# The mixture's seven block products in two PSUM chains of another order, with each sum ahead of its product

### What is the reference?

```python
def _moe2_ref(x, w_gate, w1, w2):
    N, D = x.shape                      # 2304, 512
    E = w_gate.shape[1]                 # 8 experts, F = 1024
    logits = x @ w_gate
    P = np.exp(logits - logits.max())
    for _ in range(8):
        P /= P.sum(1, keepdims=True) + 1e-09
        P /= P.sum(0, keepdims=True) + 1e-09
        P *= N / E
    out = np.zeros((N, D), dtype=np.float32)
    for e in range(E):
        h = np.maximum(x @ w1[e], 0.0)
        ye = h @ w2[e]
        out += P[:, e:e + 1] * ye
    return out

def reference(q, k, v, moe_w_in, moe_w_out, moe_s, moe_b, moe2_w_gate, moe2_w1, moe2_w2):
    x = attention(q, k, v)              # softmax within chunks of 64
    x = (s * np.maximum(x @ w_in, 0) ** 2 + b) @ w_out
    return _moe2_ref(x, w_gate, w1, w2)
```

### Which lines change?

The products are assigned to the two PSUM chains in another order. Before, VectorE made five additions a period (two of them gave U2 and U3, which the chain in `bb` and another addition went on with) and ScalarE one copy. After, bank `a` is one chain through products 0, 2, 4 and 6, tapped between them by a ScalarE copy (P1, U2), a VectorE addition (C22) and at last by the ReLU (C12), and bank `bb` holds products 1 and 3, then product 5 alone; ScalarE copies three tiles and VectorE makes three additions (C21, C22, C11). Sum n of the period before now stands ahead of product n instead of behind it, so that a period ends with products 5 and 6 in a row, and begins with a sum. The blocks come in the order C21, C22, C11, C12; the low part of C12 is made straight from PSUM. The small gate steps on TensorE move from ahead of product 6 to behind it, and VectorE's reading of their results moves behind the low part of C12. C11 has one buffer for both parities in place of two. The loads of x and the folds of the start follow the new order.

```diff
-WEIGHT_OF = (B11, T2, B21, T3, T1, T4, B22)
-PRODUCT_OF_STEP = (0, 2, None, 5, 4, 1, 6, 3)
+WEIGHT_OF = (B11, T3, T2, T4, T1, B21, B22)
+PRODUCT_OF_STEP = (0, 5, None, 3, 4, 2, 6, 1)
...
+            load_x_first(0, 2)
             load_x_first(0, 3)
-            load_x_first(0, 4)
             for step in (4, 5, 6, 7):
                 put_out(1, step)
             sp.wait_ge(fold_ready, 2 * STEPS)
-            load_x_first(0, 2)
+            load_x_first(0, 4)
             load_pair_dn(0, 1)
...
-            return ({"c21": 2, "c12": 3}, {"p1": 4, "c11": 5, "c22": 6, "c12": 7}, {}, {})[p]
+            return ({"c22": 2, "c12": 3}, {"p1": 4, "u2": 5, "c22": 6, "c12": 7}, {}, {})[p]
...
@@ -741,7 +740,7 @@
                 if n == 0:
                     if pt == 0:
                         pe.wait_ge(pair_dn_ready, pair_no(pe_, pp) + 1)
-                    pe.wait_ge(block_ready, 4 * g + 3)
+                    pe.wait_ge(block_ready, 4 * g + 2)
                 if n == 3:
                     pe.wait_ge(block_ready, 4 * g + 4)
...
-                        h = [c11(pp % 2, x) if s_ else c12(x) for x in range(2)]
+                        h = [c11(x) if s_ else c12(x) for x in range(2)]
...
-            def small_before_p3(e, t, p):
+            def small_at_end(e, t, p):
 
                 if not first_expert(e):
                     return
                 g = period_no(e, t, p)
                 if g >= 2:
-                    pe.wait_ge(c21_made, g + 1)
+                    pe.wait_ge(c11_made, g + 1)
...
+                between(e, t, p, 0)
                 if t == 0:
                     pe.wait_ge(pair_ready, 2 * pair_no(e, p) + 2)
                 if at_start:
                     pe.wait_ge(relu_made, FC * DENSE * TILES)
                 else:
-                    pe.wait_ge(c21_made, g)
+                    pe.wait_ge(c11_made, g)
                 small_read(e, t, p)
                 product(e, t, p, 0, a, True, False)
                 if at_start:
                     logits(TILES - 2)
-                between(e, t, p, 0)
+                between(e, t, p, 1)
                 if not at_start:
-                    pe.wait_ge(c12_made, g)
+                    pe.wait_ge(block_ready, 4 * g)
                 product(e, t, p, 1, bb, True, False)
-                between(e, t, p, 1)
+                between(e, t, p, 2)
                 pe.wait_ge(p1_made, g + 1)
-                product(e, t, p, 2, a, False, True)
+                product(e, t, p, 2, a, False, False)
                 if at_start:
                     turn_logits(TILES - 2)
-                between(e, t, p, 2)
                 if after_start:
                     logits(TILES - 1)
-                pe.wait_ge(u2_made, g + 1)
-                product(e, t, p, 3, bb, False, False)
                 between(e, t, p, 3)
+                pe.wait_ge(p7_made, g + 1)
+                product(e, t, p, 3, bb, False, True)
                 if after_start:
                     turn_logits(TILES - 1)
-                pe.wait_ge(block_ready, 4 * g + 1)
-                product(e, t, p, 4, a, True, False)
                 between(e, t, p, 4)
-                pe.wait_ge(u3_made, g + 1)
-                product(e, t, p, 5, bb, False, True)
+                pe.wait_ge(u2_made, g + 1)
+                product(e, t, p, 4, a, False, False)
                 between(e, t, p, 5)
-                small_before_p3(e, t, p)
+                pe.wait_ge(c21_made, g + 1)
+                product(e, t, p, 5, bb, True, True)
                 pe.wait_ge(c22_made, g + 1)
                 product(e, t, p, 6, a, False, True)
+                small_at_end(e, t, p)
...
-                a = bank_a(p)
+                a, bb = bank_a(p), bank_b(p)
                 up_due, dn_due = pair_up_due(e, t, p), pair_dn_due(e, t, p)
                 folds = fold_steps_mixture(e, t, p)
                 act.wait_ge(product_done, PRODUCTS * g + 1)
                 if not at_start:
                     act.wait_ge(block_ready, 4 * g - 1)
-                nc.scalar.activation(p1_or_c21[:, :], a, ACT.Copy).then_inc(p1_made, 1)
+                nc.scalar.activation(p1_or_c11[:, :], a, ACT.Copy).then_inc(p1_made, 1)
                 if at_start:
                     take_logits(TILES - 2)
                 if "p1" in folds:
                     fold_hi(2, folds["p1"])
                 if up_due:
                     pair_up_hi(*up_due, 0)
+                act.wait_ge(product_done, PRODUCTS * g + 2)
+                nc.scalar.activation(p7_or_c22[:, :], bb, ACT.Copy).then_inc(p7_made, 1)
                 act.wait_ge(product_done, PRODUCTS * g + 3)
-                if at_start:
-                    act.wait_ge(hid_ready, FC * DENSE * TILES)
-                nc.scalar.activation(c11(p % 2, 0), a, ACT.Relu).then_inc(block_hi_made, 1)
+                nc.scalar.activation(u2_or_c21[:, :], a, ACT.Copy).then_inc(u2_made, 1)
                 if first_expert(e) and t == 0 and p == 1:
                     take_logits(TILES - 1)
                 if up_due:
                     pair_up_hi(*up_due, 1)
-                if "c11" in folds:
-                    fold_hi(2, folds["c11"])
+                if "u2" in folds:
+                    fold_hi(2, folds["u2"])
+                act.wait_ge(c21_made, g + 1)
+                nc.scalar.activation(c21(0), u2_or_c21[:, :], ACT.Relu).then_inc(block_hi_made, 1)
+                if "c21" in folds:
+                    fold_hi(2, folds["c21"])
                 act.wait_ge(c22_made, g + 1)
-                nc.scalar.activation(c22(0), u3_or_c22[:, :], ACT.Relu).then_inc(block_hi_made, 1)
+                nc.scalar.activation(c22(0), p7_or_c22[:, :], ACT.Relu).then_inc(block_hi_made, 1)
                 if "c22" in folds:
                     fold_hi(2, folds["c22"])
                 if dn_due:
                     pair_dn_hi(*dn_due)
-                act.wait_ge(c21_made, g + 1)
-                nc.scalar.activation(c21(0), p1_or_c21[:, :], ACT.Relu).then_inc(block_hi_made, 1)
-                if "c21" in folds:
-                    fold_hi(2, folds["c21"])
-                act.wait_ge(c12_made, g + 1)
-                nc.scalar.activation(c12(0), u2_or_c12[:, :], ACT.Relu).then_inc(block_hi_made, 1)
+                act.wait_ge(c11_made, g + 1)
+                if not at_start:
+                    act.wait_ge(sum_done, SUMS * g)
+                nc.scalar.activation(c11(0), p1_or_c11[:, :], ACT.Relu).then_inc(block_hi_made, 1)
+                act.wait_ge(product_done, PRODUCTS * g + 7)
+                nc.scalar.activation(c12(0), a, ACT.Relu).then_inc(block_hi_made, 1)
                 if "c12" in folds:
...
                     fold_mix(2, 4)
-                if not at_start:
-                    dve.wait_ge(block_ready, 4 * g)
-                dve.wait_ge(p1_made, g + 1)
-                dve.wait_ge(product_done, PRODUCTS * g + 2)
-                nc.vector.tensor_tensor(u2_or_c12[:, :], bb, p1_or_c21[:, :], ALU.add).then_inc(u2_made, 1)
                 take(0)
                 if folding:
                     fold_lo(2, 4)
                 if up_due:
                     pair_up_lo(*up_due, 0)
-                dve.wait_ge(block_hi_made, 4 * g + 1)
-                rest(c11(p % 2, 0), c11(p % 2, 1), a).then_inc(block_ready, 1)
                 take(1)
-                if at_start:
-                    take_gate(TILES - 2)
                 if folding:
                     fold_mix(2, 5)
-                dve.wait_ge(product_done, PRODUCTS * g + 4)
-                nc.vector.tensor_tensor(u3_or_c22[:, :], bb, p1_or_c21[:, :], ALU.add).then_inc(u3_made, 1)
                 take(2)
                 if at_start:
                     take_dense(DENSE - 1, TILES - 1, 0)
+                    take_gate(TILES - 2)
                 if folding:
                     fold_lo(2, 5)
                     fold_mix(2, 6)
                 if up_due and not at_start:
                     pair_up_lo(*up_due, 1)
-                dve.wait_ge(product_done, PRODUCTS * g + 5)
-                dve.wait_ge(u3_made, g + 1)
-                nc.vector.tensor_tensor(u3_or_c22[:, :], a, u3_or_c22[:, :], ALU.add).then_inc(c22_made, 1)
+                dve.wait_ge(u2_made, g + 1)
+                dve.wait_ge(product_done, PRODUCTS * g + 4)
+                nc.vector.tensor_tensor(u2_or_c21[:, :], bb, u2_or_c21[:, :], ALU.add).then_inc(c21_made, 1)
+                take(3)
                 if at_start:
                     take_dense(DENSE - 1, TILES - 1, 1)
-                dve.wait_ge(block_hi_made, 4 * g + 2)
-                rest(c22(0), c22(1), u3_or_c22[:, :]).then_inc(block_ready, 1)
+                dve.wait_ge(block_hi_made, 4 * g + 1)
+                rest(c21(0), c21(1), u2_or_c21[:, :]).then_inc(block_ready, 1)
+                dve.wait_ge(p7_made, g + 1)
+                dve.wait_ge(product_done, PRODUCTS * g + 5)
```

(29 more changed lines are left out.)

### What did one profiled run look like?

One profiled execution on the slowest core, in us unless ns is written; L12 is line 12 of the kernel. 1 busy time (PEld: TensorE's weight loads), 2 busy tenths in 40 slices (PEclk: granted clock), 3 DMA queues, 4 the chain that ended last, 5 costly groups with the idle time before them and its releaser, 6 DMA issues.

```text
span 2001.6 us, 26486 instructions
## 1 busy us (share of the span) xinstructions
PE 1977.7 (99%) x11101; PEld 1803.0 (90%) x11101; DVE 1007.8 (50%) x1741; ACT 514.6 (26%) x912; POOL 0.8 (0%) x7
## 2 busy tenths in 40 slices
PE   6999999999999999999999999999999999999999
PEld 6999999998889888988889888898888988889888
DVE  6555554456655644654365345445543554365333
ACT  4333342343311211221132112211211221132111
POOL 0000000000000000000000000000000000000000
PEclk9999999999999999999999999999999999999999
DMA  5121120144513442143331334213442143331340
GB/s 180 64 64 48 38 85 1 64 153 179 206 44 113 153 142 82 61 142 132 111 112 64 131 121 153 88 56 120 153 142 81 61 143 132 111 112 63 142 142 32
DMA packets 60150, 211.18 MB, mean 106 GB/s; under 512 B 6144, under 2 KB 6144, under 8 KB 60032
## 3 DMA queue, kind: packets, MB, share of 16 engines
q1 hardware_dynamic: 60032, 209.49, 30.2%
HBM read 188.24 MB, written 21.23 MB: 105 GB/s over the span
## 4 chain that ended last, share of the span: by engine, by line
PE 96%; DVE 2%; ACT 1%; DMA 1%; issue 0%; SPq 0%; ACTq 0%; DVEq 0%
PE ps L768 40%; PE ps L727 35%; PE ps L621 9%; PE ps L639 9%; PE ps L581 1%; PE ps L560 1%; PE ps L659 0%; DMA attention<-in_k 0%; PE ps L567 0%; DVE relu L1341 0%; DVE stage L1261 0%; DMA x<-in_w_out 0%; ACT stage L977 0%; DVE folded L1252 0%; SPq L276 0%
## 5 line engine op out<-in xcount | busy, mean ns | idle before, releaser
L768 PE MATMUL ps<-w_dn_hi,hid_lo 128*128 128x512 f32 x1008 | 400.2, 397 | 0.0
L768 PE MATMUL ps<-w_dn_lo,hid_hi 128*128 128x512 f32 x1008 | 398.4, 395 | 0.0
L727 PE MATMUL ps<-xe,w_pair_hi 128*128 128x384 f32 x1536 | 392.3, 336 | 0.0
L768 PE MATMUL ps<-w_dn_hi,hid_hi 128*128 128x512 f32 x1008 | 391.9, 389 | 0.0
L727 PEld LDWEIGHTS ps<-xe,w_pair_hi 128*128 128x128 f32 x1536 | 282.1, 188 | 33.4
L727 PE MATMUL ps<-xf,w_pair_hi 128*128 128x384 f32 x1152 | 293.9, 336 | 3.8 <-issue 2.2
L727 PE MATMUL ps<-xe,w_pair_lo 128*128 128x384 f32 x768 | 256.6, 334 | 0.0
L727 PEld LDWEIGHTS ps<-xf,w_pair_hi 128*128 128x128 f32 x1152 | 210.7, 188 | 22.2 <-issue 2.7
L768 PEld LDWEIGHTS ps<-w_dn_hi,hid_lo 128*128 128x128 f32 x1008 | 188.8, 187 | 40.3
L768 PEld LDWEIGHTS ps<-w_dn_hi,hid_hi 128*128 128x128 f32 x1008 | 189.3, 188 | 20.6
L768 PEld LDWEIGHTS ps<-w_dn_lo,hid_hi 128*128 128x128 f32 x1008 | 188.9, 187 | 20.5
(11 more groups left out here) (133 smaller groups left out, 2311.6 us busy)
## 6 DMA issues: line engine op xcount, KB each, us to landing
xe<-folded_out SPq DMA_DIRECT2D x96, 768.0 KB, 4.4
xf<-folded_out SPq DMA_DIRECT2D x72, 768.0 KB, 4.4
raw_up<-in_w SPq DMA_DIRECT2D x32, 512.0 KB, 4.6
raw_dn<-in_w SPq DMA_DIRECT2D x32, 512.0 KB, 3.9
folded_out<-stage SPq DMA_DIRECT2D x21, 768.0 KB, 4.0
out<-x_or_acc SPq DMA_DIRECT2D x18, 256.0 KB, 2.0
attention<-in_q SPq DMA_DIRECT2D x17, 256.0 KB, 2.7
attention<-in_k SPq DMA_DIRECT2D x17, 256.0 KB, 3.6
```

The lines of the kernel that those rows point to most:

```text
L727: last = nc.tensor.matmul(bank, w_pair[p][w][:, WEIGHT_OF[idx], c * P:(c + 1) * P], x_of(idx)[:, x, c * TILE:(c + 1) * TILE], start=(begin ...
L768: last = nc.tensor.matmul(ps[:, 2 + kk, :], h[x][:, cols_of], w_dn[w][:, 2 * pp + s_, :], start=(pp == 0 and s_ == 0 and m == 0), stop=(pp ...
```

### How fast was the old version?

| | before |
|---|---|
| median time of 3 runs | 2006.38 us (2004.37 to 2006.98) |
| time of the profiled execution | 2003.79 us |
| its span in the profile | 2001.6 us |
| TensorE matmul busy (PE) | 1977.7 us, 99% of the span |
| TensorE weight load busy (PEld) | 1803.0 us, 90% |
| VectorE busy (DVE) | 1007.8 us, 50% |
| ScalarE busy (ACT) | 514.6 us, 26% |
| granted TensorE clock, mean | 0.998 of full speed |
| the chain of waits that ends last | PE 96%, DVE 2%, ACT 1%, DMA 1% |

### What was expected?

TensorE was taken to bound the mixture. Gate-step stalls (2 to 5 us) and the start (1 to 2 us), less some of 3.8 us of old waits, gave about +1.5 us net: 2008 us, range 2004 to 2013.

### Did it help?

The edit hardly moved the run time (+0.18%).

The changed kernel takes 2007.43 us (median of 22 runs) where the kernel before, in 22 runs, takes 2003.3 us: ratio 1.0018, 95% interval 1.0013 to 1.0024. By that ratio it is slower by about 3.6 us, 0.18% (4.1 us between the two medians). (The first three runs of before, 2006.38 us, lay high for it.)

The account below looks back on a forecast made before the run.

Parts of the forecast that it names:

- TensorE bounds, and the engines' work does not count: Mixture: TensorE waits only 3.8 us in 1.5 ms; two VectorE additions fewer and two ScalarE copies more a period cost nothing.
- Steady periods stay full: Mixture's steady periods: TensorE gets no new waits, since every matmul stays and the other engines have slack.
- the tightest new need: C22's low part, for the sum opening the next period: 3.46 us available from product 4's end, 1.7 us needed.
- the slower side's price: If C22's low part came late: some 50 periods with 0.3 us each, time near 2020 us; slower had chance 0.32.
- The gate steps lose their margin: Ten periods' ends: columns read too late for product 0, stalls 0.1 to 0.4 us, about 1 with weight splits; 2 to 5 us.
- the forecast's first term: Gate steps' read: 0.2 us, first part of 0.2 + 0.59 + 0.48 + 0.16 = 1.4 us after the next sum begins.
- The start: Start of the mixture: folds ahead of C12's low part may cost 1 to 2 us.
- the 3.8 us of old waits: TensorE's waits before, 2.2 us on issue and 1.6 us on an early VectorE addition; some of it returns.
- The net: Whole kernel: gate stalls and start costs, less some returned old waits, give about +1.5 us.

### Why was the prediction right, and where it was not?

**Main cause.** The changed kernel is 0.18% slower (about 3.6 us) because each sum now stands ahead of its product and the gate steps behind the last one, which brings some needs of TensorE closer behind the products that VectorE's work starts from, and in the first expert VectorE isn't ready. With the down weights split and the gate logits taken earlier, the first 18 periods (from ScalarE's first copy in one to its first copy in another) took 287.30 us in place of 290.73, so 3.43 us of the loss were theirs; with the gate results read earlier too they took 285.64, so 1.66 us were those. The time followed: the ratio to the kernel before went from 1.0018 (1.0013 to 1.0024) to 1.0008 (0.9999 to 1.0018) to 0.9993 (0.9984 to 1.0002). The two parts make 5.1 us, more than the 3.6: at the start TensorE's old wait of 1.6 us on a VectorE addition gave way to 0.4 and 0.3 us, 0.9 us less. That leaves 4.2 us, next to the 4.1 us between the medians.

**TensorE bounds, and the engines' work does not count: right.** The prediction said that two VectorE additions less and two ScalarE copies more a period would not show, since both engines have slack. VectorE fell by 108.7 us and ScalarE rose by 91.3 us, and a steady period took 15.64 us before and after; the last 77 periods took 1204.27 and 1204.28 us. With the new chains kept, the sums and gate steps put back where they had been and the gate results read ahead of C11's low part, the kernel took 2002.6 us against 2002.97 (ratio 0.9992, 0.9981 to 1.0003).

**Steady periods stay full: right.** C22's low part, named as the tightest new need, is named in no wait of TensorE's list, and the slower side's price of 0.3 us in some 50 periods did not come.

**The gate steps lose their margin: right mechanism, size below the range.** Forecast were 2 to 5 us in ten periods, 0.1 to 0.4 us each and about 1 us where weights are split. Reading the results earlier gave back 1.66 us: 0.04 to 0.09 us in each of six periods and 0.46 us in each of the two that split down weights behind them; the rest came from the period in which VectorE takes the peak of the gate logits (0.31 us). The read was forecast to end 1.4 us after the next sum begins, too late for a sum of 1.38 us. In a period that splits no weights the changed kernel's trace has the sum begin at 600.15 us and the read end at 601.48, 1.33 us later and so still inside it: the forecast's first term, 0.2 us from the sum's begin to the ReLU of C12, which no row gave, measured 0.10. Why such a period still lost up to 0.09 us is not shown.

**The start: the step that failed.** The prediction put 1 to 2 us there on folds ahead of C12's low part, less some of the 3.8 us of old waits. No wait in TensorE's list is on a fold. What made it wait was not in the prediction's sum at all: the low part of the next pair's down weights (three waits, 2.0 us in the list) and the last gate logits (0.8 us), together 3.43 us of those 18 periods. The prediction checked what the first sum of a period needs of the blocks, and not its other need, the pair's down weights: before, their low part was ready 1.58 us ahead of that sum, and without sum 5 and product 0 in between the sum waited 0.81 us for it. The last sum's need of the gate logits was missed in the same way. Of the old waits, forecast to come back in part, 0.9 of the 1.6 us on a VectorE addition did, and the 2.2 us at the end of the dense layer stayed.

**The net was small for want of that term.** The forecast was 1.5 us more, the measured 3.6 us. That 2008 lies so near 2007.43 is luck: the time that it started from, 2006.38 us, lay 3 us above the median of more runs (2003.3), from which the same sum gives 2004.8.

The Trainium skill bears on how the waits are read: the page "Perfetto Trace Analysis", section "Tensor Engine Instruction (MATMUL, LD_WEIGHTS)", says that a matmul's reported end is estimated, "a model, not a measurement". The traces agree: with the sums put back behind their products and the gate results read behind C11's low part, each of the eight periods with a gate step took some 0.4 us more than before, over 3 us in all, and TensorE's list of waits held 0.3 us on the gate's columns. In one of them a matmul began 0.48 us after the one ahead of it, where 0.17 us is usual. But the one ahead is shown for 0.34 us, so 0.17 of the 0.31 us of delay look busy and only 0.14 us look idle, less than any wait in that list.

### What carries over to other kernels?

Where one engine is full and the others have slack, do not count the work that moves between the others while their slack lasts; list instead every wait of the full engine that the new order moves, and for each of them all its conditions, those of the first and the last rounds too. Here those lay in rare branches: the steady 84 periods were free, and the first twelve held the whole loss. Read such losses from a mark that comes once a round on another engine; a list of waits and a busy share of 99% can hide them, as they did here.

### What did the runs show that I had not expected?

The sign of a run can mislead when a test brings its own loss: the sums put back alone measured 1.0015, almost the changed kernel's 1.0018, for another reason (C11's single buffer, 0.41 us in each of the eight periods with a gate step). Moving VectorE's reads of the gate steps (0.16 us each) ahead of one instruction took the ratio from 1.0015 to 0.9992. And the marks repeat far better than the times: in six kernels the last 77 periods took 1204.27 to 1204.28 us, while the 22 runs each of before and after spread over 8.0 and 5.6 us. Part of that spread lies far ahead of the mixture. In all six profiles TensorE idles for 2.4 us from about 20 us on; behind that the granted clock of the stretch from 24 to 28 us was 0.78 in two of them (a mean between the two levels, 1.2 and 2.4 GHz) and 1.00 in the others, for kernels that do the same work there. And of the 27 runs of before that went with three of the tests, the nine with a mean granted clock of 0.997 averaged 2005.8 us, the 17 with 0.998 averaged 2002.6. That is nearly as much as the change costs, so a few runs could hardly have shown it; how much of it comes from this one stretch is not shown.
